# An attention, routed-experts and gated-MLP kernel on one core: DVE's row sums ahead of the last gate, two more low parts on Pool, the last tile's h in halves, the last block's products by product

### Which function is being tuned?

```python
# 1: attention through 32 pack queries per head; 8 batches, 8 heads, 576 tokens, 64 wide
p_packed = sm_attn(p, k, v)              # softmax(scale * p k^T) v
out = sm_attn(q, p_packed, p_packed)
x = out.transpose(0, 2, 1, 3).reshape(4608, 512)
# 2: one of 8 experts per token
expert_idx = argmax(xn @ en.T / tau); gate_w = softmax probability of that expert
h = maximum(x[mask] @ w1[e], 0)          # w1: 512 x 1024
out[mask] = gate_w * (h @ w2[e])         # w2: 1024 x 512
# 3: gated MLP over all 4608 tokens
h = x @ w_in                             # 512 x 2048
g = h * (1 / (1 + exp(-h)))
return g @ w_out                         # 2048 x 512
```

### Which lines change?

1. **The change of phase, DVE.** The row sums and low parts of half (0, 1) are made ahead of the gate of the last step (`gate_23` of m = 71), no longer behind it.
2. **The change of phase, Pool and DVE.** Pool makes low 0, 3 and 4 (3 behind the gate of step 4 of the last group, 4 behind that of step 5) instead of 0, 4 and 6 (4 behind the gate of step 6, 6 behind that of step 7). DVE makes low 6 and not low 3.
3. **The change of phase, SP.** The loads of `raw` for halves (1, 0) and (1, 1) are issued ahead of the writes of the last step's g.
4. **The last expert tile.** Its h is turned and split in two halves of four 128-column chunks each; `down` of that tile waits for the second half before its fifth chunk.
5. **The last block.** Its second half runs product by product (0, 3, 5, 4, 6, 1, 2, counted from 0) with the four matrices inside, instead of matrix by matrix. A semaphore is raised after products 0, 5, 6 and 2; ACT's copy and DVE's additions wait for these, DVE's two output tiles change places, and Pool's scatters with them. To write this, the last two blocks stand outside TensorE's loop.

```diff
-BY_POOL = (0, 4, 6)
-BY_DVE = (1, 2, 3, 5, 7)
+BY_POOL = (0, 3, 4)
+BY_DVE = (1, 2, 5, 6, 7)
+IN_TURN = (0, 3, 5, 4, 6, 1, 2)
@@ SP
             forms_in(sp, 1, NPR - 1)
+            load_g(1, 0, 1, 0)
+            load_g(1, 0, 1, 1)
             keep_g(NGRP - 1, NPR - 1, 1, h23, g23_done, g23_out)
             keep_g(NGRP - 1, NPR - 1, 0, h01, g01_done, g01_out)
-            for c in range(2):
-                load_g(1, 0, 1, c)
@@ PE, turn_h and down
+                    if isinstance(t, int) and t == NT - 1 and c == KF // 2 - 1:
+                        mm.then_inc(hT_done, 1)
...
+                    if isinstance(t, int) and t == NT - 1 and c == KF // 2:
+                        pe.wait_ge(hT_lo, NT + 1)
@@ PE, the last block
+            def last_sums(n, par):
+                at = spots(par, 6 + par)
+                done = {0: p1_done, 5: p6_done, 6: p7_done, 2: p3_done}
+                pe.wait_ge(g_lo, 2 * n + 2)
+                for x in IN_TURN:
+                    for k in range(NPR // 2, NPR):
+                        mm = three(at[x], lambda a_: gf[1][:, a_, G_AT[x], (k - 4) * P:(k - 3) * P],
+                                   lambda b_: wo[k][:, b_, O_AT[x], :], False, k == NPR - 1 and x in CLOSES)
+                    if x in done:
+                        mm.then_inc(done[x], 1)
...
-            with pe.Fori(1, NGRP) as r:
+            with pe.Fori(1, NGRP - 1) as r:
                 for n in range(2):
                     sums(2 * r + n, n)
+            sums(NSB - 2, 0)
+            sums(NSB - 1, 1, NPR // 2)
+            last_sums(NSB - 1, 1)
@@ ACT, keep_first
+                if isinstance(n, int) and n == NSB - 1:
+                    act.wait_ge(p1_done, NPR * NGRP + 1)
+                else:
+                    act.wait_ge(g_used, 2 * n + 2)
@@ DVE
+            def split_last(half):
+                at = slice(half * KF // 2, (half + 1) * KF // 2)
+                dve.wait_ge(hT_done, NT + half)
...
-                        if i >= 5:
+                        if i in (5, 6):
                             lo_w(i - 4)
...
+            def last_up(n, par, uses):
+                q, step, m = 3 * par, 2 * NPR * NGRP + 2 * n, NPR * NGRP + 1
+                dve.wait_ge(p6_done, m)
+                dve.wait_ge(first_kept, NPR * NGRP + n + 1)
+                dve.tensor_tensor(cb[:, 3, :], bank[q + 1][:, HW:], cb[:, 0, :], ALU.add).then_inc(u_step, 1)
+                dve.wait_ge(p7_done, m)
...
+                dve.tensor_tensor(halves(o_sb[2 * par]), ps[:, q + 1:q + 3, 0:HW], ...).then_inc(o_kept, 1)
...
+                dve.wait_ge(p3_done, m)
+                dve.tensor_tensor(halves(o_sb[2 * par + 1]), halves(bank[q]), cb[:, 0:2, :], ALU.add).then_inc(o_kept, 1)
...
-            gate_23(m_last, NPR - 1)
             sub_g(0, 1)
             lo_g(0, 1)
-            for k in (5, 7):
+            gate_23(m_last, NPR - 1)
+            for k in (5, 6, 7):
                 lo_w(k)
@@ Pool
                 gate_01(NPR * (NGRP - 1) + k)
-                if k == 6:
-                    lo_w(1, 4)
-            lo_w(1, 6)
+                if k in (4, 5):
+                    lo_w(1, k - 1)
```

More of the change, by code:

```diff
@@ L913, in group, with sums @@
                         turn_x2(2 * g + 2 + i // 3, 1)
-            def sums(n, par):
+            def last_sums(n, par):
[8 more added lines that the diff above has]
+                        mm.then_inc(done[x], 1)
+            def sums(n, par, to=NPR):
                 at = spots(par, 6 + par)
@@ L919, in sums @@
                     pe.wait_ge(o_kept, 2 * n - 2)
-                for k in range(NPR):
+                for k in range(to):
                     c, j = divmod(k, 4)
@@ L1293, in keep_first @@
             def keep_first(n, par):
-                act.wait_ge(g_used, 2 * n + 2)
+                if isinstance(n, int) and n == NSB - 1:
+                    act.wait_ge(p1_done, NPR * NGRP + 1)
+                else:
+                    act.wait_ge(g_used, 2 * n + 2)
                 if past(n, 1):
@@ L1706, in _ @@
                 split_h(t)
+            def split_last(half):
+                at = slice(half * KF // 2, (half + 1) * KF // 2)
+                dve.wait_ge(hT_done, NT + half)
+                if half == 0:
+                    dve.wait_ge(down_done, NT)
+                hi, src = hT[:, 0, at].rearrange("p c k -> p (c k)"), bank[3 + half]
+                dve.tensor_copy(hi, src).then_inc(hT_hi, 1)
+                dve.wait_ge(hT_hi, NT + half)
+                dve.tensor_tensor(hT[:, 1, at].rearrange("p c k -> p (c k)"), src, hi.bitcast(F32),
+                                  ALU.subtract).then_inc(hT_lo, 1)
             def scale_first(j):
@@ L1868, in add_up @@
                     total.then_inc(o_kept, 1)
+            def last_up(n, par, uses):
[4 more added lines that the diff above has]
+                dve.wait_ge(p7_done, m)
+                dve.wait_ge(u_step, step + 1)
+                dve.tensor_tensor(cb[:, 1:3, :], halves(bank[q + 2]), twice(cb[:, 3:4, :]), ALU.add).then_inc(u_step, 1)
+                dve.wait_ge(u_step, step + 2)
+                dve.wait_ge(o_out[2 * par], 16 * uses)
+                dve.tensor_tensor(halves(o_sb[2 * par]), ps[:, q + 1:q + 3, 0:HW], twice(cb[:, 2:3, :]), ALU.add).then_inc(o_kept, 1)
+                dve.wait_ge(o_out[2 * par + 1], 16 * uses)
+                dve.wait_ge(p3_done, m)
+                dve.tensor_tensor(halves(o_sb[2 * par + 1]), halves(bank[q]), cb[:, 0:2, :], ALU.add).then_inc(o_kept, 1)
             relu_h(NT - 2)
@@ L1881, in _ @@
             keep_y(NT - 2)
-            split_h(NT - 1)
+            for half in range(2):
+                split_last(half)
             for part in range(2):
@@ L1931, in _ @@
             sums(NSB - 1, 1, NGRP - 1, last=True)
-            add_up(NSB - 1, 1, NGRP - 1)
+            last_up(NSB - 1, 1, NGRP - 1)
         @block.gpsimd
@@ L2066, in scatter_out @@
             def scatter_out(n, par):
-                for h in range(2):
+                for s, h in enumerate((1, 0) if n == NSB - 1 else (0, 1)):
                     k = 2 * n + 1 - h
-                    pool.wait_ge(o_kept, 2 * n + h + 1)
+                    pool.wait_ge(o_kept, 2 * n + s + 1)
                     pool.indirect_dma_start(out=out, out_offset=bass.IndirectOffsetOnAxis(ap=tok_u[:, k:k + 1], axis=0),
```

### What does the profiler show before the change?

One profiled execution on the slowest core, in us unless ns is written; L12 is line 12 of the kernel. 1 busy time (PEld: TensorE's weight loads), 2 busy tenths in 40 slices (PEclk: granted clock), 3 DMA queues, 4 the chain that ended last, 5 costly groups with the idle time before them and its releaser, 6 DMA issues. The chain is left out here.

```text
span 1507.4 us, 28721 instructions
## 1 busy us (share of the span) xinstructions
PE 1456.6 (97%) x10092; PEld 1324.7 (88%) x10093; DVE 1014.8 (67%) x1568; ACT 502.7 (33%) x796; POOL 528.6 (35%) x432
## 2 busy tenths in 40 slices
PE   8999889999999999999999999999998999999995
PEld 5787668887888888888899999999998999999995
DVE  3788764444444444444698888888898877777772
ACT  3667630033000102111454444444353333333331
POOL 0112367069670385251583333333242111011111
PEclk7899999999999999999999999999999999999998
DMA  7767377258651355333344444444584333333430
GB/s 299 279 242 281 120 256 153 72 178 265 149 194 63 123 201 177 102 125 126 140 120 134 126 127 130 118 126 126 168 258 152 121 132 132 132 116 134 139 111 28
DMA packets 141769, 232.74 MB, mean 154 GB/s; under 512 B 11528, under 2 KB 94856, under 8 KB 134160
## 3 DMA queue, kind: packets, MB, share of 16 engines
q1 hardware_dynamic: 104128, 145.50, 29.7%
q10 hardware_dynamic: 26448, 58.12, 12.0%
q0 software_dynamic: 11136, 28.40, 5.5%
HBM read 144.86 MB, written 87.12 MB: 154 GB/s over the span
## 5 line engine op out<-in xcount | busy, mean ns | idle before, releaser
L799 PE MATMUL ps<-wf,xf 128*128 128x256 f32 x3024 | 366.3, 284 | 7.2 <-DVE xf L1819 6.4
L799 PEld LDWEIGHTS ps<-wf,xf 128*128 128x128 f32 x3024 | 365.6, 193 | 8.0 <-DVE xf L1819 5.7
L799 PE MATMUL ps<-xf,wf 128*128 128x256 f32 x2646 | 323.7, 284 | 0.1
L799 PEld LDWEIGHTS ps<-xf,wf 128*128 128x128 f32 x2646 | 319.0, 192 | 0.3 <-ACT cb L1242 0.3
L799 PE MATMUL ps<-weights,xT 128*128 (+1 forms) x1032 | 246.4, 394 | 4.1 <-POOL weights L1944 2.9
L799 PE MATMUL ps<-weights,hT 128*128 (+1 forms) x1032 | 246.2, 394 | 2.4 <-DVE hT L1687 2.4
L799 PEld LDWEIGHTS ps<-weights,xT 128*128 128x128 f32 x1032 | 190.6, 188 | 43.4 <-issue 6.1
L799 PEld LDWEIGHTS ps<-weights,hT 128*128 128x128 f32 x1032 | 190.7, 188 | 40.8 <-issue 2.6
L1944 POOL TENSOR_TENSOR weights<-stage,weights 128x1024 fp32r<-128x1024 f32 x56 | 132.3, 2401 | 164.5 <-ACT weights L1111 164.5
L1111 ACT CAST weights<-stage 128x1024 fp32r<-128x1024 f32 x56 | 57.9, 1050 | 393.7 <-PE ps L799 296.1
L2053 POOL TENSOR_TENSOR h<-h,sg 128x512 f32<-128x512 f32 x72 | 102.0, 1417 | 193.2 <-ACT sg L1256 193.1
(11 more groups left out here) (216 smaller groups left out, 1886.6 us busy)
## 6 DMA issues: line engine op xcount, KB each, us to landing
g_rows<-h SPq DMA_DIRECT2D x144, 256.0 KB, 2.6
raw<-g_rows SPq DMA_DIRECT2D x36, 1024.0 KB, 4.9
stage<-w ACTq DMA_DIRECT2D x53, 512.0 KB, 4.1
w_forms<-fm ACTq DMA_DIRECT2D x16, 896.0 KB
x_in<-x_rows SPq DMA_DIRECT2D x43, 256.0 KB, 3.4
y_rows<-y_sb SPq DMA_DIRECT2D x43, 256.0 KB
wf_f<-w_forms SPq DMA_DIRECT2D x11, 896.0 KB, 5.8
q_sb<-qT SPq DMA_DIRECT2D x8, 1152.0 KB, 5.2
```

Source lines behind the costliest of these rows:

```text
L799: mm = pe.matmul(o, left(a_), right(b_), start=first and n == 0, stop=last and n == 2)
```

### How fast was the old version?

| | us |
|---|---|
| median of 3 runs | 1520.11 |
| lowest and highest of them | 1511.02, 1521.59 |
| the profiled execution: its time | 1509.25 |
| its span | 1507.4 |
| TensorE busy in it | 1456.6 (97%) |
| DVE, POOL, ACT busy | 1014.8, 528.6, 502.7 |

### What happened to the run time?

The edit saved 0.5% of the run time.

| | before | changed |
|---|---|---|
| median of 20 runs, us | 1516.6 | 1507.4 |
| lowest and highest | 1510.02, 1522.63 | 1501.39, 1515.59 |
| the profiled execution: time, span | 1509.25, 1507.4 | 1501.39, 1499.6 |

The changed kernel takes 0.995 of the time, with a 95% interval of 0.9934 to 0.9967: 7.6 us less, between 5.0 and 10.0. The means give the 7.6; the medians of the table are 9.2 apart, inside the interval. The forecast was 5.6 us less, within 1%. Over 20 runs the kernel before has its median at 1516.6, not at the 1520.11 of the three runs shown first, so of the 7.1 us between the forecast 1514.5 and the measured 1507.4 half is that level.

What follows compares the result with a forecast made beforehand. TensorE, busy 97% of the span, was taken as bound by its waits, above all for DVE's row sums ahead of half (1, 0). Gains 2.5 + 0.2 + 2.9 = 5.6 us off 1520.11 gave 1514.5; range 1502 to 1520.

Steps and rivals of the forecast that it cites:

- C: End of the kernel: last scatter starts 1.0 us after PE's last matmul instead of 3.9; gain 2.9 us.
- rival 3: At the end: the program's closing work, not the last scatter, sets the end; total gain 2.7, 1517.4 us; chance 0.06.
- B: Last expert tile in halves: PE waits 0.7 for `hT` and 1.3 for DVE's low parts; gain 0.2 us.
- A: Change of phase: half (1, 0) starts at 1145.9 instead of 1148.44; gain 2.5 us.
- the moved gate buys little by itself: Change of phase: putting DVE's last gate behind half (0, 1)'s sums gains little alone; no separate size given.
- Low 3: Change of phase: this low part on Pool, in turns with DVE, takes 7.1 us and ends at 1117.2.
- Low 4: Change of phase: this low part on Pool runs from 1118.5 to 1124.3; the gate of step 6 follows to 1126.2.
- Pool's low 4 takes DVE's place as what is last: Ahead of half (0, 1): Pool's late gate and ACT's casts end at 1130.3, DVE's row sums earlier, at 1127.5.
- SP's queue: Change of phase: the load of k = 7's form lands at 1133, DVE wants it at 1137.1; 2 us left.
- Rival 1: Change of phase: late Pool part and late form give back DVE's saving, only the end counts; 1517.0 us; chance 0.2.
- rival 4: Change of phase: Pool holds DVE and ACT, half (1, 0) 5.2 later; kernel 2.1 slower, 1522.2 us; chance 0.04.
- Rival 2: Half (0, 1): PE becomes the bound, clock stays 2.4 GHz; total gain 8.7, 1511.4 us; chance 0.1.

Runs made afterwards that it cites:

- a_order: Kernel before with only part A's order (gate behind the row sums, SP's loads ahead of the writes); half (1, 0) at 407.98 us from the MLP's first matmul, before 408.09.
- a_pool: Kernel before with only the low parts that Pool and DVE exchange; half (1, 0) at 405.13 us from the MLP's first matmul, before 408.09.
- third: Changed kernel with a tile of its own for the last step's h01; half (1, 0) at 404.49 us from the MLP's first matmul, changed 405.10.
- later: Changed kernel with Pool's low 3 and low 4 each one gate later; half (1, 0) at 406.32 us from the MLP's first matmul, changed 405.10.
- early: Changed kernel with half (0, 1)'s row sums ahead of step 7's additions, ACT's casts too; half (1, 0) at 406.14 us; time 0.9987 of the kernel before.
- a_only: Kernel before with the whole of part A alone; half (1, 0) at 404.97 us from the MLP's first matmul, before 408.09.
- b_undone: Changed kernel with the last tile's h turned and split whole again; last tile's first transpose to the MLP's first matmul 11.08 us, changed 9.57.
- nopool: Changed kernel, Pool leaving out low 3 and 4 but one column each, PE using high parts (wrong result); half (1, 0) at 402.09 us, changed 405.10.
- shift3: Changed kernel with Pool making low 0, 2, 3, DVE low 4, and an own tile for the last h01; half (1, 0) at 403.63 us; 0.9947 of before.

### Why was the prediction right, and which terms were off?

**C: right in mechanism and size.** 2.86 for 2.9. The copy, three additions and the first scatter are over before PE's last matmul ends (1486.2 against 1486.4); the last one starts 1.1 behind PE's end for 1.0; two blocks out of the loop cost nothing. The time from the last scatter's issue to the end of the span was 12.03 to 12.16 in all fourteen profiles, so rival 3, that something else sets the end, is refuted.

**B: right in the profiles, too narrow in the account.** 0.18 for 0.2, with waits of 0.85 and 1.39 for 0.7 and 1.3. What I left out is that the wait of 2.35 can bring the clock down; the upper bound of 1.5 reaches that by accident.

**A: right in sign and source, its term 0.5 too small, and one step wrong.** The size came from the exchange, as I argued ("the moved gate buys little by itself"): a_order 0.11, a_pool 2.96.

- Low 3: 7.29 for 7.1; its end was 376.5 from the MLP's first matmul for 376.9. The stretch from half (0, 1) to half (1, 0) was 13.30 for 13.2 (1132.7 to 1145.9).
- Low 4 was mis-sized: 5.18 for 5.8. Most of what DVE did beside it were additions out of PSUM, which do not hold it up. Pool's gate of step 6 ended at 384.6 for 385.9.
- The failed step is "Pool's low 4 takes DVE's place as what is last". DVE stayed last. The late gate of step 5 has a write behind it, and DVE's last addition waits for that write to land. I followed the write of step 6's h01 with the load behind it, and not the write of step 5's. It cost DVE 1.12 us, and by 0.79 us ACT's cast of the sums waited for DVE and not for Pool. In third, where that wait is removed, the step holds as predicted, and half (1, 0) comes 0.6 sooner.
- The two errors had opposite signs: low 4 and its gate 1.2 too late in the walk, the write 0.6 too little. Half (0, 1) started at 391.80 for 392.35, and in third at 391.19. That the term came out within 0.5 is in part luck.
- SP's queue: low 7 did not wait for its form; DVE made lows 5 to 7 in 5.89 us on end, for 5.8.

Rival 1 (A gives 0 to 0.5) and rival 4 (Pool holds DVE and ACT) are refuted by 2.99; later and early came to 406.1 to 406.3, still ahead of before. Rival 2 (PE becomes the bound at full clock, gain up to 5.6) did not come about: in a_only, b_undone and third half (0, 1) did run at full clock, and PE then waited 2.95 for DVE ahead of half (1, 0). nopool says what it would be: with no Pool part in the way at all half (1, 0) starts 6.0 earlier than before. But in that kernel 2.6 came back as clock.

The total of the timed runs, 7.6 with 5.0 to 10.0, agrees with the 6.0 of the places. The 1.8 us ahead of the last tile belong to the two executions shown. Over the 20 runs of the changed kernel the time falls as the mean granted clock rises (correlation -0.88, about 8 us for 0.01 of the clock); most of the scatter goes with it.

### What carries over to other kernels?

Where the bound is a chain on one engine ahead of two starts of TensorE, shorten the chain, here by putting the other engine's work where the two do not meet; moving a step within the chain gains at the first start what it loses at the second. When a step is made later, follow every write that waits for it to whoever reuses the tile, and not only the newest one. And before removing a wait of TensorE, ask which wait takes its place: a fall of the clock can be hidden in the first and cost its full price in the second.

### What did the runs show of the hardware?

- **DVE and Pool.** A DVE instruction with two SBUF inputs that meets a Pool part or gate lasts up to 1.1 us longer (a row sum 1.78 instead of 0.68, the plain low part 2.82 instead of 1.75). Additions of 512 columns with an input in PSUM took 0.68 to 0.69 at the change of phase in all kernels, beside Pool too. The Trainium skill (SBUF — State Buffer, SBUF: two separate sides) has a DVE instruction with two SBUF inputs and a GpSimd one that reads SBUF exclude each other, and the trace agrees by 1.78 against 0.68. Its advice elsewhere (Perfetto Trace Analysis, Optimizing Scalar/DVE Operations), that moving work between the two might not help, is half borne out: nopool puts the price of Pool's low 3 and 4 at 3.0 us, and yet a_pool gained 2.96. What counted was the place: low 3 is off DVE ahead of half (0, 1), and between the halves DVE makes three low parts in 5.89 us beside an idle Pool, where two took 6.12 before.
- **The clock behind short waits.** After waits of 2.3 to 3.5 us (2.26 in shift3, 3.53 in early) TensorE's granted clock fell to 0.50 in some executions and not in others with the same waits: after 2.35 in two of six, after 3.1 in the changed kernel and not in a_only, after 2.95 in three of four. A fall cost 1.5 us (`down` of the last tile) and 1.5 to 2.6 us (half (1, 0)). What decides which one is open.
- **The start.** The first 40 us had 0.71 of the clock in one execution, 1.00 in four and 0.83 to 0.96 in the other nine. The last tile started at 728.4 to 740.5 us, in no order with that share: 730.6 at 0.71, 735.0 at 1.00 (nopool).
